# Score buffers by tile size, four buffers of probabilities, and a new order on ScalarE

### Which function is being tuned?

```python
def _moe_ref(x, w_gate, wq, wk, wv, wo):      # x 4x768x384, E = 4 experts, Hd = 64
    logits = x @ w_gate
    topk = np.argpartition(-logits, K, axis=-1)[..., :K]          # K = 2
    ...                                        # w: softmax over the two taken
    for e in range(E):
        q = x @ wq[e]; k = x @ wk[e]; v = x @ wv[e]
        scores = scale * (q @ k.transpose(0, 2, 1))
        scores = np.where(causal, -1000000000.0, scores)
        scores = scores - scores.max(-1, keepdims=True)
        a = np.exp(scores)
        a /= a.sum(-1, keepdims=True) + 1e-09
        ye = a @ v @ wo[e]
        for kk in range(K):
            mask = topk[:, :, kk] == e
            out += mask[..., None] * w[:, :, kk:kk + 1] * ye

def _moe2_ref(x, g_ln, w_ch1, w_ch2):
    mu = np.mean(x, axis=-1, keepdims=True)
    var = np.mean((x - mu) ** 2, axis=-1, keepdims=True)
    xn = (x - mu) / np.sqrt(var + 1e-06) * g_ln
    return x + np.maximum(xn @ w_ch1, 0.0) @ w_ch2
```

### What does the change do?

The long scores of the first pair alternate between the two halves of `sc_ps`, its short scores go to one bank of `mx_ps`; in the second pair the long scores have half 0 and the short ones alternate between the banks of half 1; in the third each score has a bank of four. Scores wait for the exponential of the last step that used the same banks. Probabilities have four buffers (`pr` for long, `pr_small` for short tiles) and `nmax` has four columns. ScalarE takes the next long exponential ahead of `p_out` instead of behind it. TensorE's wait for the last eviction of the values moves from ahead of the first round's scores to ahead of its transposes. The last pair's weighted sums go ahead of its `coefs_turned`.

```diff
--- before.py
+++ after.py
@@ -158,7 +158,7 @@
         g_exp = sb("g_exp", [P, NC, E], on=p2)
         g_sum = sb("g_sum", [P, NC], on=p2)
         gate = sb("gate", [P, NC, E], on=p2)
-        nmax = sb("nmax", [P, 2], on=p2)
+        nmax = sb("nmax", [P, 4], on=p2)
         rowsum = sb("rowsum", [P, 2, 2, E], on=p2)
         coef = sb("coef", [P, 2, E], on=p2)
         stats = sb("stats", [P, 2, 6], on=p2)
@@ -174,6 +174,7 @@
         pT_upper = sb("pT_upper", [P, 2, NC + 1, P], on=p2)
         spread = sb("spread", [P, 2, E * HD], on=p2)
         coefT = sb("coefT", [P, 2, EP, P], on=p2)
+        pr_small = sb("pr_small", [P, 2, S // 2], on=p2)
         p2.close()
 
 
@@ -384,6 +385,40 @@
 
             return (nk * P, 1) if nk <= WIDE else (nk * P // 2, 2)
 
+        assert NPAIR == 3 and NC == 6
+
+        def score_banks(n):
+
+            m, last = n // PSTEPS, n // 2 % 2
+            if m == 0:
+                return (sc_ps, last, (0, 1)) if n % 2 == 0 else (mx_ps, 0, (1,))
+            if m == 1:
+                return (sc_ps, 0, (0, 1)) if n % 2 == 0 else (sc_ps, 1, (last,))
+            return ((sc_ps, 1, (0,)), (sc_ps, 0, (0,)), (sc_ps, 0, (1,)), (sc_ps, 1, (1,)))[n % 4]
+
+        def score_tile(n):
+
+            tile, group, banks = score_banks(n)
+            wd, nb = score_width(step(n)[2] + 1)
+            assert nb == len(banks)
+            group = tile[:, group, :, :] if tile is sc_ps else tile
+            return group[:, banks[0]:banks[-1] + 1, 0:wd]
+
+        def score_user(n):
+
+            _, group, banks = score_banks(n)
+            tile = score_banks(n)[0] is sc_ps
+            for other in range(n - 1, -1, -1):
+                _, g, taken = score_banks(other)
+                if (score_banks(other)[0] is sc_ps) == tile and g == group and set(taken) & set(banks):
+                    return other
+            return None
+
+        def probs(n):
+
+            wd, nb = score_width(step(n)[2] + 1)
+            return (pr if n % 2 == 0 else pr_small)[:, n // 2 % 2, 0:wd * nb]
+
 
 
         PROJ = [(m, hf) for e2 in range(EP) for m in (EP + e2, e2) for hf in range(2)]
@@ -829,10 +864,10 @@
                 slot, e, tile = step(n)
                 wd, nb = score_width(tile + 1)
                 act.wait_ge(max_ok, b * STEPS + n + 1)
-                if n >= 2:
-                    act.wait_ge(pt_full, b * ROUNDS + n // 2)
-                nc.scalar.activation(pr[:, n % 2, 0:wd * nb].rearrange("p (j k) -> p j k", j=nb),
-                                     sc_ps[:, n % 2, 0:nb, 0:wd], ACT.Exp, bias=nmax[:, n % 2:n % 2 + 1],
+                if n >= 4:
+                    act.wait_ge(pt_full, b * ROUNDS + n // 2 - 1)
+                nc.scalar.activation(probs(n).rearrange("p (j k) -> p j k", j=nb), score_tile(n), ACT.Exp,
+                                     bias=nmax[:, n % 4:n % 4 + 1],
                                      accum_out=rowsum[:, slot // 2 % 2, slot % 2, e:e + 1]).then_inc(p_ok, 1)
 
             def coefs_out(b, m):
@@ -902,9 +937,10 @@
                         if i == TURNED:
                             yt_out(b, m - 1)
                         after_pair(b, m - 1, i, IN_ROUNDS)
+                    if rd + 1 < ROUNDS:
+                        exps(b, 2 * rd + 2)
                     p_out(b, rd)
                     if rd + 1 < ROUNDS:
-                        exps(b, 2 * rd + 2)
                         exps(b, 2 * rd + 3)
                     if rd == GATE_ROUND:
                         act.wait_ge(gate_step, b * GS + 7)
@@ -1075,9 +1111,10 @@
 
 
             def maxima(b, n):
-                wd, nb = score_width(step(n)[2] + 1)
                 dve.wait_ge(sc_full, b * STEPS + n + 1)
-                dve.tensor_reduce(nmax[:, n % 2:n % 2 + 1], sc_ps[:, n % 2, 0:nb, 0:wd], AX.XY, ALU.max,
+                if n >= 4:
+                    dve.wait_ge(p_ok, b * STEPS + n - 3)
+                dve.tensor_reduce(nmax[:, n % 4:n % 4 + 1], score_tile(n), AX.XY, ALU.max,
                                   negate=True).then_inc(max_ok, 1)
 
             def p_out(b, rd):
@@ -1425,27 +1462,30 @@
             def scores(b, n):
                 _, e, tile = step(n)
                 wd, nb = score_width(tile + 1)
-                if n >= 2:
-                    pe.wait_ge(p_ok, b * STEPS + n - 1)
-                qs = slice(tile * P, (tile + 1) * P)
+                user = score_user(n)
+                if user is not None:
+                    pe.wait_ge(p_ok, b * STEPS + user + 1)
+                qs, into = slice(tile * P, (tile + 1) * P), score_tile(n)
                 for j in range(nb):
                     ks = slice(j * wd, (j + 1) * wd)
-                    pe.matmul(sc_ps[:, n % 2, j, 0:wd], q_both[:, e, qs], k_hi[:, e, ks], start=True, stop=False,
+                    pe.matmul(into[:, j, :], q_both[:, e, qs], k_hi[:, e, ks], start=True, stop=False,
                               skip_group_check=True)
-                    pe.matmul(sc_ps[:, n % 2, j, 0:wd], q_both[:, e, qs], k_lo[:, e, ks], start=False, stop=True,
+                    pe.matmul(into[:, j, :], q_both[:, e, qs], k_lo[:, e, ks], start=False, stop=True,
                               skip_group_check=True)
-                pe.matmul(sc_ps[:, n % 2, nb - 1, wd - P:wd], identb[:, :], causal[:, :], start=False, stop=True,
+                pe.matmul(into[:, nb - 1, wd - P:wd], identb[:, :], causal[:, :], start=False, stop=True,
                           skip_group_check=True).then_inc(sc_full, 1)
 
             def turned(b, rd):
 
                 pe.wait_ge(p_ok, b * STEPS + 2 * rd + 2)
-                if rd:
+                if rd == 0:
+                    pe.wait_ge(v_out, b * NC + NC)
+                else:
                     pe.wait_ge(pt_act, b * ROUNDS + rd)
                     pe.wait_ge(pt_dve, b * ROUNDS + rd)
                 for j, (n, _, _, kj) in enumerate(blocks(rd)):
                     o = j // 2 * P
-                    last = pe.transpose(tp2[:, j % 2, o:o + P], pr[:, n % 2, kj * P:(kj + 1) * P], ident[:, :])
+                    last = pe.transpose(tp2[:, j % 2, o:o + P], probs(n)[:, kj * P:(kj + 1) * P], ident[:, :])
                 last.then_inc(pt_full, 1)
 
             def weighted(b, m, a, part):
@@ -1568,7 +1608,6 @@
                         pe.wait_ge(k_both, b * NKEYS + NKEYS)
                     if tt + 1 in V_BEFORE:
                         scores(b, V_BEFORE.index(tt + 1))
-                pe.wait_ge(v_out, b * NC + NC)
                 for par in range(2):
                     pe.wait_ge(y_stored[par], 16 * (NU // 2))
                 for rd in range(ROUNDS):
@@ -1587,8 +1626,8 @@
                         weighted(b, m, 0, HALVES[i // 2 - 2])
                     if m:
                         after_pair(b, m - 1, i + 1, IN_ROUNDS)
+                weighted(b, NPAIR - 1, 1, range(NB))
                 coefs_turned(b, NPAIR - 1)
-                weighted(b, NPAIR - 1, 1, range(NB))
                 pe.wait_ge(nt_lo, b * NC + NC - 2)
                 for m in range(NPAIR):
                     if m == NPAIR - 1:
```

### What does the profiler show before the change?

One profiled execution on the slowest core, in us unless ns is written; L12 is line 12 of the kernel. 1 busy time (PEld: TensorE's weight loads), 2 busy tenths in 40 slices (PEclk: granted clock), 3 DMA queues, 4 the chain that ended last, 5 costly groups with the idle time before them and its releaser, 6 DMA issues. The chain is left out here.

```text
span 821.1 us, 18614 instructions
## 1 busy us (share of the span) xinstructions
PE 744.4 (91%) x6922; PEld 684.6 (83%) x6922; DVE 451.6 (55%) x1080; ACT 367.7 (45%) x838; POOL 134.9 (16%) x135
## 2 busy tenths in 40 slices
PE   5887898886989899989899999889899998989998
PEld 4766677775877799989778999877799997879998
DVE  6788878775757632226675223557632336764211
ACT  4677776765456522115664112456422225653210
POOL 4556656764000000000010000000000000000000
PEclk9999988888899999999999999999999999999999
DMA  6656757574100100000001000000100000000000
GB/s 168 184 130 143 182 144 190 110 155 104 36 1 1 40 30 11 20 22 2 1 1 59 20 20 1 23 1 2 58 10 11 20 20 1 1 2 1 20 20 20
DMA packets 102204, 40.77 MB, mean 50 GB/s; under 512 B 86000, under 2 KB 101488, under 8 KB 102128
## 3 DMA queue, kind: packets, MB, share of 16 engines
q1 hardware_dynamic: 101856, 38.55, 18.4%
q0 software_dynamic: 272, 1.18, 0.5%
HBM read 30.19 MB, written 9.54 MB: 48 GB/s over the span
## 5 line engine op out<-in xcount | busy, mean ns | idle before, releaser
L922 ACT ACTIVATE hT_hi<-sc_ps 128x256 fp32r<-128x256 f32 x144 | 55.2, 384 | 195.2 <-PE sc_ps L1422 195.2
L1422 PE MATMUL sc_ps<-aT_hi,w_hi 128*128 128x256 f32 x432 | 123.2, 285 | 0.0
L1422 PE MATMUL sc_ps<-aT_hi,w_lo 128*128 128x256 f32 x432 | 122.3, 283 | 0.0
L1422 PE MATMUL sc_ps<-aT_lo,w_hi 128*128 128x256 f32 x432 | 122.2, 283 | 0.0
L1264 DVE SCALAR_TENSOR_TENSOR hT_lo<-sc_ps,hT_hi 128x256 fp32r<-128x256 f32 x144 | 61.1, 424 | 74.7 <-ACT hT_hi L922 74.0
L719 POOL TENSOR_TENSOR rstd<-vare,power 128x1 f32<-128x1 f32 x24 | 13.2, 549 | 530.2 <-DVE vare L1129 530.2
L1540 PE MATMUL tp<-w_hi,hT_hi 128*128 128x384 f32 x288 | 97.3, 338 | 0.0
L1540 PE MATMUL tp<-w_hi,hT_lo 128*128 128x384 f32 x288 | 96.8, 336 | 0.0
L1540 PE MATMUL tp<-w_lo,hT_hi 128*128 128x384 f32 x288 | 96.8, 336 | 0.0
L1080 DVE TENSOR_REDUCE nmax<-sc_ps 128x1 f32<-128x768 f32 (+2 forms) x96 | 59.5, 619 | 44.4 <-PE sc_ps L1437 43.3
L1422 PEld LDWEIGHTS sc_ps<-aT_hi,w_hi 128*128 128x128 f32 x432 | 82.2, 190 | 0.7 <-issue 0.7
(11 more groups left out here) (172 smaller groups left out, 1670.7 us busy)
## 6 DMA issues: line engine op xcount, KB each, us to landing
nat_w<-in_w SPq DMA_DIRECT2D x16, 288.0 KB, 3.2
nat_k<-in_k SPq DMA_DIRECT2D x16, 288.0 KB, 3.8
nat_r<-in_r SPq DMA_DIRECT2D x16, 288.0 KB, 3.9
vc<-in_v SPq DMA_DIRECT2D x32, 144.0 KB, 2.7
stage<-in_moe_w_ch SPq DMA_DIRECT2D x6, 768.0 KB, 5.8
x_scratch<-ystage SPq DMA_DIRECT2D x16, 288.0 KB, 3.9
out<-ost SPq DMA_DIRECT2D x24, 192.0 KB, 1.9
xs<-x_scratch SPq DMA_DIRECT2D x3, 1152.0 KB, 5.8
```

What stands on the lines that cost most here:

```text
L922: nc.scalar.activation(hT_hi[:, n % FT, :], sc_ps[:, n % 4 // 2, n % 2, 0:TF], ACT.Relu).then_inc(h_hi, 1)
L1422: last = pe.matmul(o, a, c, start=(i == 0), stop=(i == len(ops) - 1), skip_group_check=True)
```

### How fast was the old version?

| | |
|---|---|
| time, median of 3 | 818.73 us (818.45 to 824.02) |
| profiled execution, its own time | 822.55 us |
| its span | 821.1 us |
| mean granted TensorE clock | 0.973 of full |
| PE busy | 744.4 us (91%) |
| PEld busy (weight loads) | 684.6 us (83%) |
| DVE busy | 451.6 us (55%) |
| ACT busy | 367.7 us (45%) |
| POOL busy | 134.9 us (16%) |

### Did it help?

The edit saved 1.4% of the run time.

| | before | after |
|---|---|---|
| time, median | 819.93 us (4 runs, 818.45 to 824.02) | 809.02 us (4 runs, 807.35 to 810.62) |
| ratio, 95% interval | | 0.9859 (0.9816 to 0.9902) |
| span of the profiled execution | 821.1 us | 807.8 us |
| PE busy | 744.4 us (91%) | 736.5 us (91%) |

The kernel became 10.9 us faster by the medians. First, the waits of PE in the changed kernel (us in total, times, longest), whole span; they answer to the earlier trace rows.

The account below looks back on a forecast made before the run. TensorE, busy 91% of the span, was taken to bound the kernel. Savings of 4 x (0.9 + 1.4) = 9.2 us gave near 809.5 us; the stated prediction was 809.0 us, range 803 to 816 us.

Parts of the forecast that it names:

- the two main mechanisms: Attention rounds: own tile for the next long score, exponential before eviction; attention's end: last weighted sums ahead of the coefficients.
- The order at the end: Attention's end: weighted sums of 1.75 us hide the 1.45 us mean wait almost whole, 1.4 us a sequence, 5.6 us.
- no new wait in the four feed-forward tiles behind: After attention's end: the coefficients' scaling ends later against TensorE's position, but four feed-forward tiles between should prevent a new wait.
- The wait for the values: TensorE's 2.1 us wait for the values' last eviction; its saving is included in 0.9 us a sequence.
- The round loop: Attention rounds: turns of 3.38 us with 1.32 us idle fall to about 2.7 us, 0.6 us saved a turn.
- the short exponential would close the loop: Attention rounds: transposes still need the short exponential, behind long exponential and eviction on ScalarE; turns of about 2.7 us.
- VectorE's gate arithmetic gives part back: Second and third round: gate arithmetic holds up the maximum for the next long exponential; no separate size given.
- later rounds have enough matmuls to fill TensorE: Rounds after the second and third: TensorE has enough matmuls to stay filled; no separate size given.
- The way to a slower kernel: Evictions behind a 0.89 us exponential delay ScalarE; each of 48 rounds loses 0.3 us net, near 828 us; slower 0.06.

### Why was the prediction right?

The forecast was 809.0 us, and 809.02 us was measured. The direction and the two main mechanisms held. That the number fits to 0.02 us is luck: the forecast took 9.2 us off the 818.7 us of three runs (which makes 809.5 us), while the traces show 14.3 us less in the four sequences. Most of the missing 5.1 us is the start value: the kernel before gave medians of 819.9, 822.2 and 822.2 us in three series, and all 20 of its runs have a median of 822.0 us, 3.3 us above the start value and 13.0 us above the changed kernel. Another 0.5 us is that 809.0 was stated where the sum gives 809.5. The rest, 1.3 us, is no more than the first stage of the kernel, which the change does not touch, varies from trace to trace (by 3 us; 1.0 us longer in the changed kernel's trace).

**Main cause.** The gain has three parts that add up. (1) At the end of each sequence's attention TensorE does 28 matmuls (1.75 us) where it used to wait 1.45 us for a normalised tile: with that order put back alone this stretch grew by 7.0 us over four sequences. (2) New score and probability buffers shorten the rounds by 4.0 us together with ScalarE's new order; this is read from the traces of before and after, and no run put back both alone. (3) TensorE no longer waits for the last eviction of the values before the first scores: with that wait put back alone the stretch ahead of the first transposes grew by 2.9 us. Together 13.9 us, beside 14.3 us read directly from the traces of before and after.

**The order at the end.** The prediction took the mean wait of 1.45 us and said it is hidden almost whole, 5.6 us in all, with no new wait in the four feed-forward tiles behind. The mechanism was right; the size was 6.7 us. The term is too small because a wait row was taken for the cost of the wait: a sequence became 1.67 us shorter in the mean for waits listed at 1.45 us, and in the last one 1.73 us for a wait listed at 1.56 us.

**The wait for the values.** The prediction gave it no size of its own; its row lists 2.1 us, 0.5 us a sequence. It was worth 0.7 us. The trace of before, last sequence, has the last matmul of the values and the first of the next score:

```profile
690.33 0.28 PE L1422 MATMUL tp<-wvg_hi,aT_lo 128*128 128x260 f32 x1
691.09 0.44 PE L1433 MATMUL sc_ps<-k_hi,q_both 128*128 128x384 f32 x1 [0.48 <-ACT v_sb L877]
```

The same two in the changed kernel:

```profile
680.47 0.28 PE L1459 MATMUL tp<-wvg_hi,aT_lo 128*128 128x260 f32 x1
680.59 0.34 PE L1471 MATMUL sc_ps<-k_hi,q_both 128*128 128x384 f32 x1
```

The step from one to the other is 0.76 us with the wait and 0.12 us without. So 0.64 us are lost where the row says 0.48, and the first matmul after the stop holds the engine 0.1 us longer (0.44 us, not 0.34). The Trainium skill, page "Perfetto Trace Analysis", section "Tensor Engine Instruction (MATMUL, LD_WEIGHTS)", says that the end of a TensorE instruction in a profile is estimated from its size and not observed. The trace fits it: a 260-column matmul is listed with 0.28 us and the next one starts 0.12 us after it, so idle time that is counted from a listed end comes out shorter than what is lost between two starts.

**The round loop.** Before, the next long score waited for the long exponential. The prediction said that the short exponential would close the loop instead, with turns of about 2.7 us where there were 3.38, that VectorE's gate arithmetic gives part back, and that later rounds have enough matmuls to fill TensorE; with the wait for the values, 0.9 us a sequence. The new wait is the one it named: 11.2 us of transposes waiting for the short exponential, after 13.2 us of long scores waiting for the long one. In the last sequence, from which the 3.38 us were read, the first two turns are 3.07 and 2.33 us, mean 2.7 as forecast. In the first three sequences the first four turns are 3.26, 2.5, 3.95 and 2.75 us, mean 3.1 us. The prediction put no number on what the gate gives back: with the gate's arithmetic left out the third turn fell from 3.95 to 2.92 us, the fourth grew by 0.4 us, and a sequence took 0.6 us less. That later rounds are full was not quite so. In the second pair a score waited 0.38 us for a long exponential; only the rows of the weight loads show it in full, and that turn became 0.2 us shorter:

```profile
716.38 0.19 PEld L1433 LDWEIGHTS sc_ps<-k_hi,q_both 128*128 128x128 f32 x1 [0.38 <-ACT pr L834]
```

Rounds and values together brought 1.8 us a sequence, twice the 0.9 us of the prediction; in the rounds alone that is 1.0 us.

**What the prediction did not separate.** It credited both the buffers and ScalarE's new order. With the old order and the new buffers the rounds took 159.0 us, with both 159.5 us, with the new order alone 161.9 us, with neither 163.5 us. The order helps only where the buffers are missing. With the buffers it gains nothing on the whole: the first turn is 0.2 us longer, the second 0.6 us shorter, the third, with the gate, 0.9 us longer and the fourth 0.4 us shorter. The third is longer because an exponential whose maximum is late then stands in front of an eviction that is ready. The Trainium skill, page "Perfetto Trace Analysis", section "Optimization Strategy", says that a gap which repeats on the engine that should be saturated can mean too few buffers for the next tile. This case agrees: the 1.32 us gap that came back in two successive turns was of that kind, and the buffers alone account for all that the rounds gained.

**The way to a slower kernel** that it named was that evictions held up behind a long exponential cost each of the 48 rounds 0.3 us. Such a delay exists, but its cost shows mainly in the turn with the gate, 0.7 us more than before the change, and by 0.1 to 0.2 us in a turn of the third pair.

### What carries over to other kernels?

Before an order is changed to get round a wait, write the loop that remains with a new buffer in place: here the buffers alone gave the whole gain of the rounds, and the new order put a blocked instruction ahead of a ready one on an engine that worked through them in that order. A wait at the end of a phase is worth a look at what independent work stands right behind it; swapping two lines gave half of the whole gain. Compare starts of the same instruction in two traces, stage by stage, and look at the granted clock of each stage first: at a clock of 1.0 they resolved 0.1 us where the medians had an interval of 7 us, and they showed the cost of waits that the table of waits lists too small. A forecast that hits the time is not yet right in its terms: here they fell short by 5 us.

### What did the runs show of the hardware?

- In the loop the transposes start later after their release than in the code without a loop. The first three sequences run in a loop and the last is written out behind it. Before its transposes TensorE waits on three semaphores, before a score on one. The changed kernel, third and last sequence, the read behind the short exponential and the transposes that it releases:

```profile
540.10 0.19 ACT L869 ACTIVATION_READ_ACCUMULATOR pr_small<-mx_ps,nmax 128x1 f32 x1
540.53 0.84 PE L1488 MATMUL tp<-ident,pr 128*128 128x128 f32 x6 [0.45 <-ACT pr_small L869]
...
686.51 0.19 ACT L869 ACTIVATION_READ_ACCUMULATOR pr_small<-mx_ps,nmax 128x1 f32 x1
686.76 0.88 PE L1488 MATMUL tp<-ident,pr 128*128 128x128 f32 x6 [0.27 <-ACT pr_small L869]
```

  That is 0.24 us from release to start in the loop and 0.05 us behind it. Scores that wait for an exponential start 0.05 us after its accumulator read in both. So turns that a wait before the transposes closes are longer in the loop (3.26, 2.48 and 3.95 us against 3.07, 2.33 and 3.87 us), those that TensorE's work fills are not (4.06 and 4.06 us). The kernel before shows the same where its transposes waited (eighth turn, 3.54 against 3.36 us) and not where its scores did (3.38 us in both). The change thus moved the waits of the first three turns to the dearer place. Whether the number of semaphores or the loop's computed values cost this was not tried.
- An exponential that also sums its row releases its readers late. In the trace of before:

```profile
693.43 0.89 ACT L834 ACTIVATE pr<-sc_ps,nmax 128x768 f32<-128x768 f32 x1
694.21 0.20 ACT L834 ACTIVATION_READ_ACCUMULATOR pr<-sc_ps,nmax 128x1 f32 x1
```

  The read of the accumulator runs to 694.41 us and the waiting matmul starts at 694.47 us, 1.04 us after the exponential began. An eviction without such a read (0.39 us from 690.64 us) ended 0.06 us before the matmul that waited for it. The Trainium skill, page "ScalarE: Activation LUTs", section "What ACT_TABLE_LOAD costs", gives about 280 ns + 0.833 ns an element for an activation with a bias per partition, 920 ns for 768 elements as an estimate from it; the trace agrees (0.89 to 0.90 us). The read behind it is what a sum of such durations misses.
